# Weight slots of the first MLP redistributed over the fold, the attention and the first block

**Trace summary.** How to read it: one execution, slowest core, us unless ns; L and a number is a source line. 1 busy time by engine, 2 the same in 40 slices (tenths; PEclk the granted TensorE clock), 3 DMA queues, 4 the chain that set the end, 5 groups by cost and what they waited for, 6 DMA issues and landing times.

```text
span 1110.1 us, 16457 instructions
## 1 busy us (share of the span) xinstructions
PE 1080.5 (97%) x6292; PEld 888.2 (80%) x6292; DVE 722.4 (65%) x995; ACT 585.0 (53%) x968; POOL 175.2 (16%) x136
## 2 busy tenths in 40 slices
PE   7998998989999999999999999999999999999998
PEld 6877776768888888888888888888888888888886
DVE  4169998999999999999999998822112121211211
ACT  4456777567767777866866777612212131221311
POOL 4024562431122112012122100100000000000000
PEclk9999999999999999999999999999999999999999
DMA  9779994101211211211210143320102010020001
GB/s 301 199 167 238 269 258 124 48 20 38 76 40 41 94 42 47 85 57 47 81 61 28 57 151 116 133 95 6 71 0 76 0 38 38 0 76 0 38 1 39
DMA packets 123038, 91.37 MB, mean 82 GB/s; under 512 B 89596, under 2 KB 105980, under 8 KB 119804
## 3 DMA queue, kind: packets, MB, share of 16 engines
q1 hardware_dynamic: 120124, 85.68, 25.9%
q10 hardware_dynamic: 2880, 5.24, 1.3%
HBM read 62.59 MB, written 28.31 MB: 82 GB/s over the span
## 4 chain that ended last, share of the span: by engine, by line
PE 52%; DVE 37%; issue 7%; ACT 3%; DMA 1%; ACTq 0%; SPq 0%; DVEq 0%
PE banks L1295 24%; PE banks L1311 11%; DVE nr L1184 7%; DVE nr L1181 6%; DVE nr L1188 5%; PE banks L1279 5%; DVE sq L1164 4%; DVE g_lo L1193 4%; PE banks L227 4%; PE banks L726 4%; DVE poly L1171 4%; PE banks L745 1%; DVE probs L638 1%; DVE neg_max L629 1%; DVE poly L1174 1%
## 5 line engine op out<-in xcount | busy, mean ns | idle before, releaser
L1279 PE MATMUL banks<-g_hi,weights 128*128 128x512 f32 x768 | 252.5, 391 | 5.9 <-DVE g_lo L1193 5.9
L227 PE MATMUL banks<-x_hi,weights 128*128 128x512 f32 x768 | 251.6, 390 | 0.0
L1295 PE MATMUL banks<-x_hi,weights 128*128 128x512 f32 x768 | 244.3, 389 | 0.0
L1225 DVE TENSOR_TENSOR nr<-habs,banks 128x512 f32<-128x512 f32 x48 | 33.0, 688 | 250.7 <-ACT habs L1107 250.7
L1279 PEld LDWEIGHTS banks<-g_hi,weights 128*128 128x128 f32 x768 | 144.2, 188 | 40.2 <-DVE g_lo L1193 10.0
L1295 PEld LDWEIGHTS banks<-x_hi,weights 128*128 128x128 f32 x768 | 144.1, 188 | 30.0
L227 PEld LDWEIGHTS banks<-x_hi,weights 128*128 128x128 f32 x768 | 144.1, 188 | 29.9
L1107 ACT ACTIVATE habs<-banks 128x512 f32<-128x512 f32 x48 | 28.6, 595 | 239.1 <-PE banks L1295 239.1
L1279 PE MATMUL banks<-g_lo,weights 128*128 128x512 f32 x384 | 149.5, 389 | 0.0
L227 PE MATMUL banks<-x_lo,weights 128*128 128x512 f32 x384 | 149.4, 389 | 0.0
L1295 PE MATMUL banks<-x_lo,weights 128*128 128x512 f32 x384 | 149.4, 389 | 0.0
(11 more groups left out here) (85 smaller groups left out, 1549.9 us busy)
## 6 DMA issues: line engine op xcount, KB each, us to landing
x_raw<-x_transposed_dram SPq DMA_DIRECT2D x11, 1024.0 KB, 4.8
second_mlp_weights_dram<-split SPq DMA_DIRECT2D x16, 512.0 KB, 3.0
weights<-second_mlp_weights_dram SPq DMA_DIRECT2D x8, 1024.0 KB, 5.0
v_sb<-in_v SPq DMA_DIRECT2D x44, 160.0 KB
qk_sb<-in_q SPq DMA_DIRECT2D x24, 256.0 KB, 4.3
x_transposed_dram<-y_sb SPq DMA_DIRECT2D x6, 1024.0 KB, 4.5
x_transposed_dram<-xt_sb ACTq DMA_DIRECT2D x20, 256.0 KB, 3.4
out<-y_sb SPq DMA_DIRECT2D x5, 1024.0 KB, 4.2
```

The lines of the kernel that those rows point to most:

```text
L227: last = nc.tensor.matmul(to[:, :], slot[:, m, a, cols], x[:, c, :], start=c == 0 and n == 0, stop=c == KC - 1 and n == 2)
L1279: last = nc.tensor.matmul(bank[4 + c][:, :], slot[:, m, a, cols], g[:, m % G_BUFS, :], start=m == 0 and n == 0, stop=m == SLOTS - 1 and n ...
L1295: last = nc.tensor.matmul(bank[2 * (j % 2) + w][:, :], bslot[:, j, 2 + 2 * w + a, cols], x[:, c, :], start=c == 0 and n == 0, stop=c == KC ...
```

**Timings so far.**

- median of 3 runs: 1114.2 us (1111.99 to 1114.22)
- profiled execution, span: 1110.1 us
- PE busy: 1080.5 us (97%)
- DVE busy: 722.4 us (65%)
- ACT busy: 585.0 us (53%)
- POOL busy: 175.2 us (16%)

**Task.**

```python
# attention: 4 batches, 8 heads, 768 tokens, head size 64; chunks of 32 queries,
# context 16 left and 8 right, 8 memory keys; softmax(q k^T / 8) v
out[:, :, c0:c1] = softmax(q_c @ [mem_k, k_ctx]^T * scale) @ [mem_v, v_ctx]
x = attention output as (3072, 512)
# first MLP, 512 -> 2048 -> 512
h = x @ w_in
g = (a0 + a1 h + a2 h^2 + a3 h^3) / (1 + |b0||h| + |b1| h^2 + 1e-6)
x = g @ w_out
# second MLP, 512 -> 1024 -> 1024 -> 512
out = (((x @ w1) * (x @ w2)) @ w3) @ w_out2
```

**Patch.** The order in which the slots are filled becomes 10, 11, 15, 0, 1 (in the fold), 2 to 7 (in attention), 8, 9, 12, 13, 14 (in the first block). In the fold GpSimd splits three slots, places the memory keys, and splits two more (slots 0 and 1, whose place the raw `w_out2` held) when that matrix has been split. In attention every second tile has a half, behind a wait for that tile's normalising multiplication on VectorE. In the first block ScalarE makes hi at the end of a step, and GpSimd makes only lo, behind a wait for a `g_ready` of VectorE.

```diff
-KEPT = 12
-EARLY = 2
+FOLD_SLOTS = 12
+EARLY_SLOTS, LATE_SLOTS, REST_SLOTS = (10, 11, 15, 0, 1), (2, 3, 4, 5, 6, 7), (8, 9, 12, 13, 14)
+FILLED = EARLY_SLOTS + LATE_SLOTS + REST_SLOTS
+EARLY, LATE, REST = 2 * len(EARLY_SLOTS), 2 * len(LATE_SLOTS), 2 * len(REST_SLOTS)
+OWN = 3
-X_LO_AT = (18, 19)
+X_LO_AT = (19, 21)
...
+def piece(n):
+    return FILLED[n // 2], n % 2
+def pieces_of(m):
+    return 2 * (FILLED.index(m) + 1)
...
+        def next_raw(n):
+            sp.wait_ge(raw_split, n - 1)
+            load_raw(n)
...
-            if i < EARLY - 1:
-                for w in range(2):
-                    sp.wait_ge(raw_split, i * 2 + w + 1)
-                    load_raw(FIRST + i + 1, w)
+            if i < EARLY // 2:
+                for n in range(2):
+                    next_raw(2 * i + 2 + n)
...
-            if t < LATE:
-                sp.wait_ge(raw_split, 2 * EARLY + t + 1)
-                load_raw(*sh.late(t + 2))
+            if t % 2 == 0:
+                next_raw(EARLY + 2 + t // 2)
...
-        for n in range(2 * EARLY):
-            sh.split_weights(pool, weights, ones, n, n // 2 + 1, FIRST + n // 2, n % 2)
+        for n in range(2 * OWN):
+            sh.split_weights(pool, weights, ones, n)
         pool.wait_ge(turned_copied, 1)
         place_mem(0)
         place_mem(1)
+        pool.wait_ge(wo2_split, JS)
+        for n in range(2 * OWN, EARLY):
+            sh.split_weights(pool, weights, ones, n)
         pool.wait_ge(folded, JS)
         for u in range(2):
             pool.wait_ge(wf_stored[u], 16 * (JS // 2 + 1))
-        for t in range(LATE):
+        for t in range(TILES):
             if t % 3 == 0 and t // 3 + 2 < 2 * B:
                 place_mem(t // 3 + 2)
-            m, w = sh.late(t)
-            sh.split_weights(pool, weights, ones, 2 * EARLY + t, EARLY + t // 2 + 1, m, w)
+            if t % 2 == 0:
+                pool.wait_ge(normalised, t + 1)
+                sh.split_weights(pool, weights, ones, EARLY + t // 2)
             if t in X_LO_AT:
                 x_lo_odd(1 + 2 * X_LO_AT.index(t))
...
-        for t in range(LATE, LATE + REST):
-            m, w = sh.late(t)
-            pool.wait_ge(g_lo_ready, t - LATE + 1)
-            sh.split_weights(pool, weights, ones, 2 * EARLY + t, EARLY + t // 2 + 1, m, w)
+        for n in range(REST):
+            m, w = piece(EARLY + LATE + n)
+            hi, lo = sh.parts(weights, m, w)
+            pool.wait_ge(rest_hi_ready, n + 1)
+            pool.wait_ge(g_ready, n + 2)
+            pool.tensor_tensor(out=lo, in0=sh.raw[:, w, :], in1=f32(hi), op=ALU.subtract).then_inc(sh.raw_split, 1)
...
+        def rest_hi(n):
+            m, w = piece(EARLY + LATE + n)
+            act.wait_ge(sh.raw_loaded[w], ((EARLY + LATE + n) // 2 + 1) * 16)
+            nc.scalar.activation(sh.parts(weights, m, w)[0], sh.raw[:, w, :], ACT.Copy).then_inc(rest_hi_ready, 1)
...
         step(0, 0)
         tail.copy_xT(B - 1, TPB - 1)
+        rest_hi(0)
         step(0, 1)
         tail.store_x(B - 1, TPB - 1)
-        with act.Fori(0, NBLK - 1) as i:
+        rest_hi(1)
+        for m in range(2, SLOTS):
+            step(0, m)
+            if m < REST:
+                rest_hi(m)
+        step(1, 0, y_before=0)
+        step(1, 1)
+        with act.Fori(1, NBLK - 1) as i:
```

More of the change, by code:

```diff
@@ L66 @@
 SLOTS = FF // P
-KEPT = 12
-EARLY = 2
+FOLD_SLOTS = 12
 AHEAD = BLK // P
-FIRST = KEPT - EARLY
-LATE = 2 * FIRST
-REST = 2 * (SLOTS - KEPT)
+EARLY_SLOTS, LATE_SLOTS, REST_SLOTS = (10, 11, 15, 0, 1), (2, 3, 4, 5, 6, 7), (8, 9, 12, 13, 14)
+FILLED = EARLY_SLOTS + LATE_SLOTS + REST_SLOTS
+EARLY, LATE, REST = 2 * len(EARLY_SLOTS), 2 * len(LATE_SLOTS), 2 * len(REST_SLOTS)
+OWN = 3
 JS = F2 // P
@@ L174, in __init__, with load_raw @@
         self.xt_stored = [sem(f"xt_stored{u}") for u in range(2)]
-    def late(self, t):
-        return (t // 2 if t < LATE else KEPT + (t - LATE) // 2), t % 2
-    def load_raw(self, sp, win_v, wout_v, m, w):
+    def load_raw(self, sp, win_v, wout_v, n):
+        m, w = piece(n)
         if w == 0:
@@ L186, in load_raw, with parts, split_weights @@
             sp.dma_start(self.raw[:, 1, :], wout_v[m, :, :]).then_inc(self.raw_loaded[1], 16)
-    def split_weights(self, pool, weights, ones, n, count, m, w):
-        hi, lo = [weights[:, (4 * m + a) * BLK:(4 * m + a + 1) * BLK] for a in (2 * w, 2 * w + 1)]
-        pool.wait_ge(self.raw_loaded[w], count * 16)
+    def parts(self, weights, m, w):
+        return [weights[:, (4 * m + a) * BLK:(4 * m + a + 1) * BLK] for a in (2 * w, 2 * w + 1)]
+    def split_weights(self, pool, weights, ones, n):
+        m, w = piece(n)
+        hi, lo = self.parts(weights, m, w)
+        pool.wait_ge(self.raw_loaded[w], (n // 2 + 1) * 16)
         pool.tensor_tensor(out=hi, in0=self.raw[:, w, :], in1=ones[:, :].broadcast_to([P, BLK]),
@@ L247, in sem2 @@
         return [sem(f"{name}{i}") for i in range(2)]
-    fold = Place(nc, base, base + KEPT * 4 * BLK * 4)
+    fold = Place(nc, base, base + FOLD_SLOTS * 4 * BLK * 4)
     wo2_raw = fold("wo2_raw", [P, JS, DM])
@@ L257, in attention_and_weights @@
     wf = fold("wf", [P, 2, DM])
-    top = Place(nc, base + KEPT * 4 * BLK * 4, base + SLOTS * 4 * BLK * 4)
+    top = Place(nc, base + FOLD_SLOTS * 4 * BLK * 4, base + SLOTS * 4 * BLK * 4)
     v_sb = top("v_sb", [P, V_BUFS, 2, DM])
@@ L363, in store_wf, with load_raw @@
             sp.dma_start(bweights[i, :, 0:BLK], wf[:, i % 2, :]).then_inc(wf_stored[i % 2], 16)
-        def load_raw(m, w):
-            sh.load_raw(sp, win_v, wout_v, m, w)
+        def load_raw(n):
+            sh.load_raw(sp, win_v, wout_v, n)
+        def next_raw(n):
+            sp.wait_ge(raw_split, n - 1)
+            load_raw(n)
         for u in range(2):
@@ L377, in _ @@
                 .then_inc(wo2_loaded[n], 16)
-        for w in range(2):
-            load_raw(FIRST, w)
+        for n in range(2):
+            load_raw(n)
         for i in range(2):
@@ L409, in _ @@
                 load_v(0, 2)
-                for w in range(2):
-                    sp.wait_ge(raw_split, 2 * EARLY - 1 + w)
-                    load_raw(0, w)
             if i == 5:
@@ L799, in tile_step @@
                 pe.wait_ge(turned_copied, 1 + TURNED * 2 * B)
-                pe.wait_ge(raw_split, 2 * EARLY + 2)
+                pe.wait_ge(raw_split, pieces_of(0))
                 h_product(nc, pe, sh, slot_a, bank[7], 0, 0)
@@ L803, in tile_step @@
                 pe.wait_ge(centred, TILES)
-                pe.wait_ge(raw_split, 2 * EARLY + 2 * (pos - 2))
+                pe.wait_ge(raw_split, pieces_of(pos - 3))
                 h_product(nc, pe, sh, slot_a, bank[pos - 3], 0, pos - 3)
@@ L880, in mlps @@
     w_out_done, y_done = sem("w_out_done"), sem("y_done")
+    rest_hi_ready = sem("rest_hi_ready")
     y_act, y_dve, y_stored = sem("y_act"), sem("y_dve"), sem("y_stored")
@@ L925, in _ @@
         load(xT, 1)
-        for t in range(LATE, LATE + REST - 2):
-            sp.wait_ge(sh.raw_split, 2 * EARLY + t + 1)
-            sh.load_raw(sp, win_v, wout_v, *sh.late(t + 2))
+        for n in range(EARLY + LATE + 2, 2 * SLOTS):
+            sp.wait_ge(sh.raw_split, n - 1)
+            sh.load_raw(sp, win_v, wout_v, n)
         for u in range(2):
@@ L1260, in start_h @@
         def start_h(i, m):
[L1261 to L1264, removed]
+            if m >= 3:
+                pe.wait_ge(sh.raw_split, pieces_of(m))
             h_product(nc, pe, sh, slot, bank[m % 4], i, m)
```

**Effect.** New time over old: 0.9884, so faster.

| | before | changed |
|---|---|---|
| median of 4 runs | 1114.2 us (1112.0 to 1114.8) | 1101.0 us (1099.1 to 1101.5) |
| profiled execution, span | 1110.1 us | 1099.7 us |
| PE busy | 1080.5 us | 1079.6 us |
| DVE busy | 722.4 us | 696.0 us |
| ACT busy | 585.0 us | 590.0 us |

The ratio is 0.9884, 95% interval 0.9871 to 0.9897: 13.2 us less, against 15.7 us forecast (1098.5 us; its terms, 7.5 and 8, add up to 15.5). The profiled execution of the changed kernel was the slowest of its four; that of before, by its span, was the fastest of its four and not one apart from those timed.

The account below looks back on a forecast made before the run. TensorE was taken to bound the kernel, but to wait for VectorE in attention and the first MLP block. 1114.2 - 7.5 (first block) - 8 (attention) gave about 1098.5 us, 1093 to 1106 in 8 of 10 cases.

Parts of the forecast that it names:

- the first-block part: First MLP block: GpSimd keeps only the subtraction, run beside the polynomial steps that read PSUM; 7.5 us back, nearly all lost.
- the mechanism as forecast: First MLP block: VectorE's SBUF-only steps are slow because GpSimd works at the same time; 1.83 us more per slot.
- Attention: Attention: splits fit behind the multiplication, 12 halves instead of 20; VectorE wins about 13.7 us, of which 8 us count.
- The fold: Fold: six more halves loaded and split while GpSimd is mostly idle; no effect expected, at worst 1 us from queued loads.
- The pile-up: Fold and early attention: SyncE's waits hold back stores and loads, TensorE stands some 20 us, 1119 us; slower given 0.05.

**Why the prediction was right, and what was sized wrong.**

**The main cause.** A VectorE step with two SBUF inputs stands until a running GpSimd operation that reads SBUF is over. Before, both GpSimd operations of each split (hi and lo of one half) lay on just such steps in the first MLP block (1.53 and 1.67 us instead of 0.7 each), which made VectorE's slot 6.58 us long against TensorE's 5.44. The change leaves one GpSimd operation per half, with ScalarE making hi, and puts it beside steps that read PSUM. TensorE's matmuls in 200 to 260 us went from 232 to 266, and from the last attention tile to the end the trace is 8.3 us shorter. Put into the kernel before by itself, the first-block part brought 1113.9 us down to 1105.7: 8.2 of the 13.2 us. The forecast for it was 7.5 us, and the mechanism as forecast.

The traces, by the start of the normalising multiplication in tiles 0, 19 and 23 (us):

| kernel | to tile 0 | 0 to 19 | 19 to 23 | 23 to the end |
|---|---|---|---|---|
| before | 66.43 | 94.76 | 23.13 | 925.8 |
| before, with the first-block part alone | 66.53 | 97.32 | 22.25 | 917.6 |
| changed | 67.40 | 89.07 | 25.74 | 917.5 |
| changed, subtraction behind `g_lo` | 67.15 | 89.10 | 25.65 | 922.1 |
| changed, GpSimd makes hi too | 66.66 | 89.07 | 24.09 | 921.7 |

**Place against amount.** Started 2.0 us later, behind `g_lo` instead of `g_ready`, the same subtraction made the kernel 4.8 us slower (1105.8 us), since it met two SBUF-only steps (4.6 us in the last column). With GpSimd making the rounded part too, but behind `g_ready`, the time was 2.4 us longer (1103.4 us), and the last column 4.2 us longer; the traced execution happened to have 2.4 us less in start and attention. By the traces the better place brought 4.1 us of the block's 8.3 and ScalarE's roundings the other 4.2, and the changed kernel needs both.

**Attention: the size was wrong.** The prediction reckoned that VectorE would win 13.7 us on the multiplication and that 8 us of it would count, since TensorE waited only 10.6 us there. This is the term that was mis-sized: fold and attention together brought about 5 us (1105.7 to 1101.0), and 2.1 us in the traces of before and changed. The traces scatter: up to tile 23, before and the kernel with the first-block part alone, with the same attention, differ by 1.8 us, and the three with the changed attention by 2.4 us. The step that failed is that 8 of TensorE's 10.6 us of waiting would simply go. Three parts:
- VectorE's gain on the multiplication was forecast as 24 x (1.53 - 0.96) = 13.7 us from the median; the durations were uneven (0.96 to 1.88 us), and the sum went from 33.0 to 23.0 us, 10.0. The small `rsums` step gave 5.0 more (9.6 to 4.6 us), which was not foreseen.
- TensorE's wait for the multiplication went from 10.6 to 4.2 us, but its waits for ScalarE's copies from 2.4 to 4.9. In tiles 0 to 19 the gain was 5.7 us: there TensorE's own matmuls and transposes are now 77% of the chain of waits.
- In the last four tiles 2.6 us were given back. VectorE's wait for ScalarE's `x_hi` rose from 1.2 to 3.5 us, and after pauses of 1.2, 2.0 and 2.0 us in TensorE its granted clock fell to 1.2 GHz twice instead of once, so that the transposes of tiles 20 and 21 took 1.72 and 1.80 us instead of 1.08. The second fall cost 1.65 us: with matmuls that nobody reads put into the two 2.0 us pauses the clock stayed up, and these tiles took 24.1 us instead of 25.7. But in another execution of the same attention, without such matmuls, the clock fell only once, and they took 24.1 us too. So these 1.65 us are partly the luck of the traced execution.

That the splits wait for the normalising multiplication shows no gain in the whole time: without the wait the kernel took 1100.0 us (ratio to before 0.9877, against 0.9884), with 5 of 24 multiplications slowed and tiles 0 to 19 1.2 us longer (90.3 against 89.1). What counted most in attention was 12 halves instead of 20.

**The fold** was forecast as free, and no loss was found. The first multiplication came 1.0 us later in the changed kernel's trace (67.4 against 66.4 us), but at 65.8, 66.2 and 67.1 us in three kernels with the same fold: that is the spread from one execution to the next. TensorE stayed full in 28 to 60 us, and its waits for the fold's loads were 5.9 us before and 6.3 after. The pile-up that the prediction feared in SyncE's queue, some 20 us of waiting behind the splits, did not happen.

**What stays open:** the medians differ by 13.2 us and the traces by 10.4; the rest lies between executions. The table shows differences of that kind and size in the attention (one kernel 1.8 us longer, one 2.4 us shorter, with the same code), but which of them the timed executions had is not known. In the last four tiles some 1.0 us beside the clock's 1.65 is not explained.

**What to carry to other kernels.**

When GpSimd helps beside a busy VectorE, look at which VectorE steps its operations fall on: put them beside steps that read PSUM, by waiting on the semaphore of the last SBUF-only step ahead of them, and check that the operation is over before the next one. Here 2.0 us of start time was worth 4.8 us of 1101. When a variant's whole time says one thing, compare its stretches too: two executions of the same attention differed by 2.4 us, enough to hide half of what a variant of the first block cost. Count what the other engine can still give before booking a gain: VectorE's 15 us in attention became about 5.

**What the runs showed that was not expected.**

The exclusion runs both ways, and it chains. With its subtraction started behind `g_lo`, GpSimd came 0.2 us after the start of a VectorE step with two SBUF inputs; its 1.29 us became 1.68, and the next VectorE step then went from 0.69 to 1.79 us.

Even a VectorE operation on 8 columns stands. Before, in the stretch of one attention tile:

```profile
113.52 1.04 POOL L193 TENSOR_TENSOR weights<-raw_w,ones 128x512 fp32r<-128x512 f32 x1 [1.33 <-DMA raw_w<-in_moe_w_in]
113.58 1.01 DVE L654 TENSOR_SCALAR rsums<-sums 128x8 f32<-128x8 f32 x1
114.62 0.20 DVE L656 RECIPROCAL rsums<-rsums 128x8 f32<-128x8 f32 x1
```

The addition to 8 sums took 1.01 us, to the end of GpSimd's operation, against 0.16 us alone, though it has a single tensor input. The Trainium skill, SBUF — State Buffer, section "Who interferes with whom", names `tensor_scalar` among the operations that can take both ports. The maximum and sum reductions kept to 0.94 to 0.96 us in all tiles of both traces, whether GpSimd worked or not; the same section says that a `tensor_reduce` never contends on this chip.
